# Convolution tap shared between ScalarE and GpSimd in a fused convolution, gated MLP and rational MLP

### What does this kernel compute?

```python
w = softmax(weight)                                   # 8 heads x 7 taps
out = np.einsum('hk,bskhg->bshg', w, x_unfolded)      # causal convolution
x = out.reshape(B * S, D)                             # 8192 x 192
gate = 1.0 / (1.0 + np.exp(-(x @ w_gate)))            # 192 -> 1536
x = gate * (x @ w_val) @ w_out                        # 1536 -> 192
h = x @ w_in                                          # 192 -> 2048
P = a[0] + a[1] * h + a[2] * h**2 + a[3] * h**3
Q = 1.0 + np.abs(b[0]) * np.abs(h) + np.abs(b[1]) * h**2
out = (P / (Q + 1e-06)) @ w_out2                      # 2048 -> 192
```

### What does the change do?

For the chunks after the first, the second tap leaves VectorE. ScalarE multiplies the shifted input by the tap's weight into a buffer of its own, and GpSimd adds that buffer to the convolution's sum between the first tap (ScalarE) and the third (VectorE). The scratch of the DMA descriptors is halved beside the new buffer of 3 KB per partition. GpSimd's list for a chunk begins one call later, so that the split of the last gated tile of window 2 moves to the end of the list. The lists of all engines are reordered: over a hundred calls change places, most by one or two.

```diff
+        second_tap = sb("second_tap", [P, BLOCKS, HALF])
...
+            def scale_second_tap(chunk):
+                if is_chunk(chunk):
+                    act.wait_ge(x_in, 16 * (chunk + 1))
+                    after(act, conv_step, (chunk - 1) * taps + 2)
+                    if isinstance(chunk, int) and chunk == 1:
+                        act.wait_ge(soft_dve, 6)
+                    nc.scalar.activation(second_tap[:], x_raw[:, :, 1:1 + HALF], ACT.Copy,
+                                         scale=tap_w[:, 1:2]).then_inc(second_tap_done, 1)
...
+            def add_second_tap(chunk):
+                if is_chunk(chunk):
+                    pool.wait_ge(conv_step, chunk * taps + 1)
+                    pool.wait_ge(second_tap_done, chunk)
+                    nc.gpsimd.tensor_tensor(conv[:], conv[:], second_tap[:], ALU.add).then_inc(conv_step, 1)
...
-    nc = bacc.Bacc("TRN2", target_bir_lowering=False, num_devices=1, dynamic_dma_scratch_size=1024)
+    nc = bacc.Bacc("TRN2", target_bir_lowering=False, num_devices=1, dynamic_dma_scratch_size=512)
```

TensorE, the start of a chunk's list:

```diff
                 down_gated(i - 1, 3, 0)
                 down_gated(i - 1, 3, 1)
                 down_gated(i - 1, 3, 2)
+                up_gate(i, 0, 0)
                 down_fraction(i - 1, 2, 1)
-                up_gate(i, 0, 0)
                 up_gate(i, 0, 1)
```

ScalarE, the start of a chunk's list and the place of the second tap:

```diff
                 exp(i - 1, 3, 0)
+                log(i - 1, 3, 1)
                 round_gated(i - 1, 3, 0)
-                log(i - 1, 3, 1)
                 exp(i - 1, 3, 1)
-                round_gated(i - 1, 3, 1)
+                slope(i, 0, 0)
                 magnitude(i, 0, 0)
-                slope(i, 0, 0)
                 round_x0_tail(i)
                 slope(i, 0, 1)
                 magnitude(i, 0, 1)
-                round_x0_main(i)
+                round_gated(i - 1, 3, 1)
                 round_gated(i - 1, 3, 2)
                 square(i, 0, 0)
+                round_x0_main(i)
                 square(i, 0, 1)
+                log(i, 0, 0)
                 copy_x1_part(i)
...
                 square(i, 1, 0)
-                log(i, 0, 1)
+                scale_second_tap(i + 1)
                 exp(i, 0, 1)
```

GpSimd, a chunk's list:

```diff
             def chunk(i):
-                split_gated(i - 1, 2, 2)
                 low_fraction(i - 1, 2, 0)
...
                 split_gated(i, 0, 1)
+                low_fraction(i, 0, 0)
                 split_gated(i, 0, 2)
-                low_fraction(i, 0, 0)
+                add_second_tap(i + 1)
                 low_fraction(i, 0, 1)
...
                 split_gated(i, 2, 1)
+                split_gated(i, 2, 2)
```

VectorE, the taps in a chunk's list:

```diff
                 split_x1_tail(i)
-                conv_tap(i + 1, 1)
...
                 quadratic(i, 1, 0)
-                conv_tap(i + 1, 2)
...
                 high_fraction(i, 0, 1)
-                rest(i, 0, 0)
+                conv_tap(i + 1, 2)
                 product(i, 0, 1)
                 gate(i, 1, 0)
+                conv_tap(i + 1, 3)
                 gate(i, 1, 1)
-                conv_tap(i + 1, 3)
...
                 quadratic(i, 2, 0)
+                conv_tap(i + 1, 4)
...
                 gate(i, 2, 2)
-                conv_tap(i + 1, 4)
...
+                conv_tap(i + 1, 5)
                 quadratic(i, 3, 0)
...
-                conv_tap(i + 1, 5)
+                conv_tap(i + 1, 6)
                 denominator(i, 3, 1)
...
-                conv_tap(i + 1, 6)
                 rest(i, 2, 1)
```

More of the change, by code:

```diff
@@ L625, in _ @@
             down_gated(1, 1, 0)
+            down_gated(1, 1, 1)
             up_gate(1, 2, 0)
+            up_h(1, 2, 1)
             up_gate(1, 2, 1)
-            up_h(1, 2, 1)
             up_gate(1, 2, 2)
@@ L925, in _ @@
             round_weights_tail("val", 1)
+            first_tap(1)
+            round_gated(0, 0, 1)
             sigmoid(0, 1, 0)
-            round_gated(0, 0, 1)
             round_gated(0, 0, 2)
@@ L932, in _ @@
             round_weights_tail("out1", 0)
-            first_tap(1)
+            scale_second_tap(1)
             round_weights_main("in", 0)
+            round_weights_tail("in", 0)
             round_gated(0, 1, 0)
             round_gated(0, 1, 1)
+            round_gated(0, 1, 2)
             sigmoid(0, 2, 0)
-            round_gated(0, 1, 2)
             sigmoid(0, 2, 1)
-            round_weights_tail("in", 0)
+            sigmoid(0, 2, 2)
+            round_weights_main("in", 1)
             round_gated(0, 2, 0)
-            sigmoid(0, 2, 2)
+            round_weights_tail("in", 1)
             round_gated(0, 2, 1)
-            round_weights_main("in", 1)
             sigmoid(0, 3, 0)
-            round_weights_tail("in", 1)
+            round_gated(0, 2, 2)
             sigmoid(0, 3, 1)
-            round_gated(0, 2, 2)
             round_weights_main("out2", 0)
@@ L955, in _ @@
             round_gated(0, 3, 2)
+            first_tap(2)
             round_weights_tail("out2", 0)
+            round_x1_main(1)
+            copy_x1_part(1)
             sigmoid(1, 0, 0)
-            first_tap(2)
-            copy_x1_part(1)
-            round_x1_main(1)
             sigmoid(1, 0, 1)
@@ L963, in _ @@
             round_x1_tail(1)
+            scale_second_tap(2)
+            sigmoid(1, 0, 2)
             round_gated(1, 0, 0)
-            sigmoid(1, 0, 2)
             round_gated(1, 0, 1)
+            round_gated(1, 0, 2)
             magnitude(1, 1, 0)
@@ L989, in _ @@
             sigmoid(1, 2, 0)
+            slope(1, 2, 1)
             sigmoid(1, 2, 1)
@@ L1059, in chunk @@
                 log_table()
+                exp(i, 1, 0)
+                round_gated(i, 1, 0)
+                magnitude(i, 2, 0)
+                slope(i, 2, 0)
                 log(i, 1, 1)
-                exp(i, 1, 0)
-                slope(i, 2, 0)
-                magnitude(i, 2, 0)
                 slope(i, 2, 1)
                 magnitude(i, 2, 1)
-                round_gated(i, 1, 0)
                 round_gated(i, 1, 1)
                 square(i, 2, 0)
+                round_gated(i, 1, 2)
                 exp(i, 1, 1)
                 square(i, 2, 1)
-                round_gated(i, 1, 2)
+                copy_out_tail(i)
+                log(i, 2, 0)
                 sigmoid_table()
-                copy_out_main(i)
-                copy_out_tail(i)
                 sigmoid(i, 2, 0)
@@ L1101, in _ @@
             log_table()
+            exp(*late(-4))
+            log(*late(-3))
             round_gated(chunks - 1, 3, 0)
-            log(*late(-3))
-            exp(*late(-4))
+            slope(*late(-2))
             magnitude(*late(-2))
-            slope(*late(-2))
+            exp(*late(-3))
             round_gated(chunks - 1, 3, 1)
-            exp(*late(-3))
+            magnitude(*late(-1))
             slope(*late(-1))
-            magnitude(*late(-1))
+            square(*late(-2))
             round_gated(chunks - 1, 3, 2)
-            square(*late(-2))
             square(*late(-1))
@@ L1129, in _ @@
             square(*late(1))
+            slope_minus(*late(2))
             magnitude(*late(2))
-            slope_minus(*late(2))
             log(*late(1))
+            exp(*late(1))
+            magnitude(*late(3))
             slope_minus(*late(3))
-            exp(*late(1))
             square(*late(2))
-            magnitude(*late(3))
+            copy_out_tail(chunks)
             copy_out_main(chunks)
             log(*late(2))
-            copy_out_tail(chunks)
             square(*late(3))
+            slope_minus(*late(4))
             magnitude(*late(4))
-            slope_minus(*late(4))
             exp(*late(2))
+            log(*late(3))
+            square(*late(4))
             magnitude(*late(5))
-            square(*late(4))
-            log(*late(3))
             exp(*late(3))
@@ L1207, in _ @@
             split_gated(0, 0, 2)
+            add_second_tap(1)
             split_gated(0, 1, 0)
@@ L1217, in _ @@
             split_gated(0, 3, 2)
+            add_second_tap(2)
             split_gated(1, 0, 0)
@@ L1495, in _ @@
             split_weights_tail("val", 1)
-            gate(0, 1, 0)
             split_weights_main("out1", 0)
             split_weights_tail("out1", 0)
-            conv_tap(1, 1)
+            gate(0, 1, 0)
             gate(0, 1, 1)
+            gate(0, 1, 2)
+            split_weights_main("in", 0)
             conv_tap(1, 2)
-            gate(0, 1, 2)
+            split_weights_tail("in", 0)
             gate(0, 2, 0)
@@ L1505, in _ @@
             conv_tap(1, 4)
+            gate(0, 2, 1)
             conv_tap(1, 5)
-            gate(0, 2, 1)
-            split_weights_main("in", 0)
             gate(0, 2, 2)
-            split_weights_tail("in", 0)
+            split_weights_main("in", 1)
+            split_weights_tail("in", 1)
+            gate(0, 3, 0)
             conv_tap(1, 6)
-            gate(0, 3, 0)
-            split_weights_main("in", 1)
             gate(0, 3, 1)
-            split_weights_tail("in", 1)
             gate(0, 3, 2)
```

(59 more changed lines are left out.)

113 lines of the change are left out of this document (54 added, 59 removed).

### Where does the old version spend its time?

The page is one execution under the profiler, slowest core; times in us unless marked ns, Lnnn a source line. Parts: engine busy times, 40 slices in busy tenths (PEclk is TensorE's granted clock), DMA queues, the critical chain, the costliest instruction groups (busy, mean ns, idle before and its releaser), DMA issues.

```text
span 1278.5 us, 16918 instructions
## 1 busy us (share of the span) xinstructions
PE 1231.7 (96%) x5452; PEld 1020.5 (80%) x5452; DVE 1220.7 (95%) x1168; ACT 1127.8 (88%) x1306; POOL 693.1 (54%) x340
## 2 busy tenths in 40 slices
PE   8999999999999999999999999999999999999888
PEld 6878888888888888888888888888887888888752
DVE  7899999999999999999999999999999999999988
ACT  6699999898999899898998999999898998999774
POOL 2435565565645646555555655646556565655642
PEclk9999999999999999999999999999999999999989
DMA  8000010000100000000000100000000000000100
GB/s 235 22 21 1 1 34 1 14 21 8 25 0 12 21 12 21 0 19 14 12 21 5 28 0 12 21 12 21 0 12 21 12 21 0 21 1 13 37 13 13
DMA packets 17592, 24.84 MB, mean 19 GB/s; under 512 B 2336, under 2 KB 11680, under 8 KB 17568
## 3 DMA queue, kind: packets, MB, share of 16 engines
q1 hardware_dynamic: 15648, 22.47, 6.1%
q10 hardware_dynamic: 1920, 2.07, 0.7%
HBM read 14.31 MB, written 6.29 MB: 16 GB/s over the span
## 4 chain that ended last, share of the span: by engine, by line
PE 59%; DVE 18%; issue 14%; POOL 6%; ACT 3%; DVEq 0%; DMA 0%; POOLq 0%; ACTq 0%
PE up_ps L427 8%; PE up_ps L431 7%; PE up_ps L430 7%; PE up_ps L428 7%; PE up_ps L429 7%; POOL gated_low L1184 5%; PE acc_main L435 5%; PE acc_tail L439 4%; PE acc_main L436 4%; PE acc_tail L437 4%; PE acc_main L438 4%; DVE denom L1364 3%; DVE denom L1427 3%; DVE conv L1293 2%; DVE numer L1382 2%
## 5 line engine op out<-in xcount | busy, mean ns | idle before, releaser
L1193 POOL TENSOR_TENSOR frac_low<-denom,seed 128x1024 fp32r<-128x1024 f32 x121 | 380.9, 3148 | 394.1 <-DVE denom L1436 394.1
L1184 POOL TENSOR_TENSOR gated_low<-gated,gated_high 128x512 fp32r<-128x512 f32 x192 | 276.7, 1453 | 144.1 <-ACT gated_high L847 144.1
L427 PE MATMUL up_ps<-x_high,up_high 128*128 128x512 f32 x637 | 252.6, 397 | 31.8 <-DVE gated L1356 16.3
L431 PE MATMUL up_ps<-x_tail_low,up_tail 128*128 128x512 f32 x637 | 242.4, 381 | 0.0
L430 PE MATMUL up_ps<-x_tail_high,up_tail 128*128 128x512 f32 x637 | 242.3, 380 | 0.0
L428 PE MATMUL up_ps<-x_high,up_low 128*128 128x512 f32 x637 | 242.2, 380 | 0.0
L429 PE MATMUL up_ps<-x_low,up_high 128*128 128x512 f32 x637 | 242.0, 380 | 0.0
L427 PEld LDWEIGHTS up_ps<-x_high,up_high 128*128 128x128 f32 x637 | 120.6, 189 | 86.5 <-DVE gated L1356 30.4
L867 ACT ACTIVATE numer<-up_ps,coef 128x1024 f32<-128x1024 f32 x122 | 146.8, 1203 | 42.0 <-PE up_ps L431 39.9
L1374 DVE TENSOR_TENSOR numer<-up_ps,numer 128x1024 f32<-128x1024 f32 x128 | 156.0, 1219 | 19.5 <-ACT numer L867 11.7
L887 ACT ACTIVATE up_ps<-up_ps,root_b 128x1024 f32<-128x1024 f32 x128 | 138.6, 1083 | 30.8 <-DVE numer L1382 29.3
(11 more groups left out here) (121 smaller groups left out, 2300.2 us busy)
## 6 DMA issues: line engine op xcount, KB each, us to landing
x_raw<-x_chunks SPq DMA_DIRECT2D x16, 393.0 KB, 3.1
out_chunks<-out_main SPq DMA_DIRECT2D x16, 256.0 KB, 2.0
tail_twice<-conv SPq DMA_DIRECT2D x60, 64.0 KB, 2.0
out_chunks<-tail_part SPq DMA_DIRECT2D x16, 128.0 KB, 2.3
numer<-w_out SPq DMA_DIRECT2D x1, 1536.0 KB, 9.2
seed<-w_out ACTq DMA_DIRECT2D x1, 1152.0 KB, 12.4
denom<-w_in SPq DMA_DIRECT2D x2, 512.0 KB, 5.0
gated<-w_out SPq DMA_DIRECT2D x4, 192.0 KB, 2.7
```

Of the source, the lines that this page charges most:

```text
L427: nc.tensor.matmul(acc, up_high[:, cols], alternate(x["high"][:]), start=True, stop=False)
L431: return nc.tensor.matmul(acc, up_tail[:, cols], alternate(x["tail_low"][:]), start=False, stop=True)
L1184: nc.gpsimd.tensor_tensor(gated_low[:, b], gated[:, b], gated_high[:, b], ALU.subtract).then_inc(gated_low_done, 1)
L1193: nc.gpsimd.tensor_tensor(ring(frac_low, j, 2, LOW_RING), ring(denom, j), ring(seed, j), ALU.mult).then_inc(frac_low_done, 1)
```

### What were the times without the change?

| | before |
|---|---|
| median of the timed runs | 1278.86 us (1276.64 to 1280.6) |
| the profiled execution | 1280.39 us, span 1278.5 us |
| TensorE matmuls, busy | 1231.7 us (96%) |
| VectorE, busy | 1220.7 us (95%) |
| ScalarE, busy | 1127.8 us (88%) |
| GpSimd, busy | 693.1 us (54%) |
| chain of work that ended last | PE 59%, DVE 18%, issue 14%, POOL 6%, ACT 3% |

### What did the forecast say?

The prediction took VectorE as the limit, with TensorE some 3.5 us per chunk behind. It counted 1.0 us saved per chunk over 14 chunks, the new orders as even: 1278.9 - 14 gives about 1265 us, between 1254 and 1279.

### Did it help?

The kernel now needs 1.0% more time.

| | before | after |
|---|---|---|
| median of the timed runs | 1279.45 us (1276.64 to 1280.6) | 1292.27 us (1290.38 to 1292.51) |
| ratio | | 1.0100, 95% interval 1.0087 to 1.0112 |
| span of the profiled execution | 1278.5 us | 1288.5 us |
| step of a chunk in the loop | 77.14 us | 77.57 us |

The kernel became 1.0% slower. The forecast was 1265 us, between 1254 and 1279, with 0.73 for faster.

The account below looks back on a forecast made before the run.

Parts of the forecast that it names:

- VectorE is relieved of about 19 us: Convolution taps on VectorE: one of six, mean 1.353 us, leaves it, relieving VectorE of about 19 us over 14 to 15 chunks.
- The new orders I count as even: Reordered lists: gate matmuls ahead of a down projection may cost 0.2 us per chunk; other places may win as much.
- I count 1.0 us per chunk: Saving expected from the tap leaving VectorE, not all of it coming back: 1.0 us per chunk over 14 chunks, 14 us.
- Neither addition lies on the path by itself: ScalarE's extra scaling (0.927 us) and GpSimd's extra addition (estimated 2.2 us) were each claimed to be off the path.
- The forecast's way to a slower kernel: ScalarE's extra work and later input rounding delay gate matmuls, 1.6 us per chunk net, about 1287 us; slower had 0.15.
- VectorE is the limit, with TensorE 3.5 us per chunk behind it: Steady loop: VectorE waits little and limits; a chunk takes about 76.9 us, its matmuls need only 73.4 us.

### Why was the prediction wrong?

**The main cause.** In the new lists one short VectorE instruction per chunk, the subtraction that splits the next chunk's input tail (128x512, both inputs in SBUF), starts 0.18 us behind a GpSimd subtraction. It goes on only when that one is nearly done and takes 1.65 us in place of 0.68, and the high fraction behind it meets the next GpSimd instruction and takes 2.22 us in place of 1.28. A third GpSimd instruction, held by the high fraction in turn, takes 2.26 us in place of 1.27. TensorE waits for both engines there: 0.87 us for that low part and 1.10 us for a PSUM bank that VectorE frees. With the call moved back these waits are 0.34 us and none, and a chunk takes 1.8 us less (75.79 in place of 77.57). It is shown from both sides: with this one VectorE call moved to its old place the kernel took 1263.75 us in place of 1292.27, and with all calls in place but the one GpSimd instruction reduced to a fill it took 1264.36 us. The kernel before took 1279.45 us. In sum: the new lists cost 2.05 us per chunk, nearly all of it by this collision, and moving the tap gave back 1.62 us.

**"VectorE is relieved of about 19 us."** This step failed. I multiplied the taps' mean of 1.353 us by 14 chunks. Four of six taps took 1.01 us and two took about 2 us, since they started behind GpSimd; the mean was no cost of a tap but a count of collisions. The new lists took the collisions off the taps (1.012 us each) and put more on the rest, the high fraction and the split: VectorE's busy time rose by 9.0 us with 15 instructions fewer.

**"The new orders I count as even."** This failed, and it decided the sign. The new lists alone, with the tap still on VectorE, added 2.05 us per chunk (the kernel took 1308.97 us). With the one call moved back as well and the tap still on VectorE it was 1286.39 us, so 1.8 of the 2.05 us are the one collision (79.19 - 77.41). I looked for the lists' cost on TensorE, at the gate matmuls that moved ahead of a down projection, and priced that at 0.2 us. The cost was in a call that I had not weighed, on the engine that sets the pace.

**"I count 1.0 us per chunk" for the tap.** The sign was right and the size too small: in the new lists moving the tap gave 1.62 us per chunk, the same with the split's collision in place (79.19 to 77.57 us) and without it (77.41 to 75.79 us). But that is more than a tap of 1.01 us can give, and not the mechanism of the forecast alone: with six taps on VectorE, another tap started 0.17 us behind a GpSimd instruction and took 1.92 us, and with five no tap did. What the tap is worth without such a meeting stays open. It also depends on the lists. Moved in the old lists, with ScalarE's scaling ahead of a chain that TensorE waits for (18.0 us of waits in 800 us), it made the kernel slower: 1286.89 us.

**"Neither addition lies on the path by itself."** Right for the kernel after: TensorE's two long waits of a chunk are there in the new lists without the additions too (0.87 and 1.10 us). The forecast's way to a slower kernel, extra ScalarE work that holds up the gate matmuls, was not the one that happened, and that its 1287 us lay near the outcome was luck.

**"VectorE is the limit, with TensorE 3.5 us per chunk behind it."** Half right. A chunk's matmuls, 0.216 us apart, do take 73.4 us. But with GpSimd's reads almost all left out the steps were 75.41 us with six taps on VectorE and the old lists, and 75.56 us with five and the new ones, so there a tap less on VectorE bought nothing. TensorE stood for 0.8 us of them and lost the other 1.2 us in slower starts around its waits. With the split moved back and six further moves of calls the step was 75.12 us; what holds it there stays open.

**Smaller terms.** The lists of the first two chunks cost 2.0 us. Two falls of TensorE's clock to 1.2 GHz for 3.41 us each cost 3.1 us in the profiled run. Both fell at the start of a chunk, where TensorE stands longest in this version (0.87 and 1.10 us), and no version without that collision had one before 1178 us. What exactly sets them off stays open.

### What carries over to other kernels?

Before taking a mean duration as a price, look at its parts: here an instruction with two SBUF inputs on VectorE that showed 1.0 and 2.0 us for the same shape was meeting GpSimd, and the longer value moved to another instruction when the lists changed. In a loop whose steps repeat to 0.05 us, a start that is 0.03 to 0.2 us on the wrong side of a GpSimd start makes the instruction nearly 1 us longer in every round, so read VectorE's and GpSimd's timelines of one round side by side after every reordering. Then look where the other engines wait: two lengthened instructions of the same kind per chunk (1.74 and 2.22 us in place of 1.28) stayed in the versions that are faster than the kernel before. Try single calls before a whole new order is thrown away: the same change with one call put back went from 1.0% slower to 1.2% faster, and with six further moves to 1.7% faster (1257.3 us).

### What did the runs show of the hardware that was not expected?

- The collision costs in both directions. A GpSimd multiplication of 4 columns took 0.95 us in the mean, and 0.20 us where no two-input VectorE instruction was ahead of it; GpSimd's 128x1024 product took 2.37 us alone and mostly 3.2 to 3.3 us when it started 0.24 us behind a VectorE product or high fraction.
- VectorE goes on about 0.2 us before the recorded end of the GpSimd instruction that held it: a tap that started at 519.85 us and took 2.05 us must have begun its own 1.01 us at about 520.89 us, and GpSimd's 1.26 us from 519.82 us end at 521.08 us.
- VectorE instructions with one input in PSUM were untouched: the quadratic and cubic steps took 1.22 and 1.28 us in every version.
